# Attention and two expert layers on one core: a separate buffer for the first quad's turned points, and layer-one weight splits at other points of each quad

### What is the reference?

```python
B, N, m, C = 2, 11456, 32, 128            # points, inducing points, channels
h   = mab(inducing, x)                    # softmax(scale * I @ x.T) @ x : pooling over all points
att = mab(x, h)                           # each point attends to the 32 pooled rows
y1  = moe(att.reshape(B*N, C), w1a, w2a)  # top-1 of 8 experts, 128 -> 1024 (ReLU) -> 128
out = moe(y1, w1b, w2b)                   # a second layer of 8 experts, router with modality bias
```

### What was edited?

The ring of places grows from three quads to four. Quad 0 gets the fourth place for itself, and quads 1 to 11 rotate through the other three, so that each of these still waits for the scores of the quad three before it. ScalarE's wait for the DRAM store ahead of quad 3 is dropped. `high_up` moves from the end of a quad's step to just before `exp_points`; `low_up` moves from the end of the step to just after `maxima` and before `accumulate`.

```diff
@@ -38,7 +38,7 @@
 
 
     WARM = 20
-    XR_N, XT_N, STREAMS = 4, 3, 4
+    XR_N, XT_N, STREAMS = 4, 4, 4
 
     TJ, TQ = 4, 125
     CT = TJ * TQ
@@ -233,6 +233,10 @@
 
             return (ups[3], y1)[q % 2]
 
+        def xt_place(q):
+
+            return XT_N - 1 if q == 0 else (q - 1) % (XT_N - 1)
+
         def quad_of(g):
 
             q = next(k for k, gs in enumerate(CHUNKS) if g in gs)
@@ -376,7 +380,7 @@
             for q in range(NQ):
                 if q == 1:
                     sp.wait_ge(s["lo_ready"], STREAMS)
-                    sp.dma_start(XTD, xT[:, 0:STREAMS, :].rearrange("p g n -> p (g n)")).then_inc(s["x_stored"], 16)
+                    sp.dma_start(XTD, xT[:, (XT_N - 1) * STREAMS:XT_N * STREAMS, :].rearrange("p g n -> p (g n)")).then_inc(s["x_stored"], 16)
                 if q >= 1 and q - 1 + XR_N < NQ:
                     sp.wait_ge(s["mixed_in"], q)
                     load_points(q - 1 + XR_N)
@@ -630,12 +634,10 @@
 
             def high_points(g):
                 q, k = quad_of(g)
-                slot = q % XT_N * STREAMS + k
+                slot = xt_place(q) * STREAMS + k
                 act.wait_ge(s["x_transposed"], g + 1)
                 if q >= XT_N:
-                    act.wait_ge(s["scores_done"], q - XT_N + 1)
-                if q == XT_N:
-                    act.wait_ge(s["x_stored"], 16)
+                    act.wait_ge(s["scores_done"], q - (XT_N - 1) + 1)
                 nc.scalar.activation(xT[:, slot, 0:CT], ups[g % 3][:, 0:CT], ACT.Copy, scale=S_X).then_inc(
                     s["hi_ready"], 1)
 
@@ -670,11 +672,11 @@
                     copy_points(q - 1)
                 for g in nxt[0:2]:
                     high_points(g)
+                if 0 <= q - W1B_FROM < NE:
+                    high_up(q - W1B_FROM)
                 exp_points(q)
                 for g in nxt[2:]:
                     high_points(g)
-                if 0 <= q - W1B_FROM < NE:
-                    high_up(q - W1B_FROM)
             copy_points(NQ - 1)
             act.wait_ge(s["dve_setup_steps"], D_MNEG)
             for b in range(NB):
@@ -911,14 +913,14 @@
                 for g in nxt[0:2]:
                     low_points(g)
                 maxima(q)
+                if 0 <= q - W1B_FROM < NE:
+                    low_up(q - W1B_FROM)
                 if q >= 1:
                     accumulate(q - 1)
                 for g in nxt[2:]:
                     low_points(g)
                 if q % QB == TWICE:
                     keep_twice(q)
-                if 0 <= q - W1B_FROM < NE:
-                    low_up(q - W1B_FROM)
                 if q == 0:
                     v.wait_ge(s["pool_setup"], 1)
                 if q == 2:
@@ -1310,7 +1312,7 @@
                 for n, (il, xl) in enumerate(((0, 0), (1, 0), (0, 1))):
                     for k in range(len(CHUNKS[q])):
                         ins = mm(sbank(q)[k * M:(k + 1) * M, 0:CT], ind16[:, il, :],
-                                 xT[:, q % XT_N * STREAMS + k, xl * CT:(xl + 1) * CT], start=n == 0, stop=n == 2)
+                                 xT[:, xt_place(q) * STREAMS + k, xl * CT:(xl + 1) * CT], start=n == 0, stop=n == 2)
                 ins.then_inc(s["scores_done"], 1)
 
             def turn_weights(q):
```

### What does the profiler show before the change?

One profiled execution on the slowest core, in us unless ns is written; L12 is line 12 of the kernel. 1 busy time (PEld: TensorE's weight loads), 2 busy tenths in 40 slices (PEclk: granted clock), 3 DMA queues, 4 the chain that ended last, 5 costly groups with the idle time before them and its releaser, 6 DMA issues.

```text
span 1023.8 us, 27617 instructions
## 1 busy us (share of the span) xinstructions
PE 963.8 (94%) x6388; PEld 499.5 (49%) x6388; DVE 770.3 (75%) x2205; ACT 659.2 (64%) x1606; POOL 345.1 (34%) x564
## 2 busy tenths in 40 slices
PE   7777777999999999999999999999999999999896
PEld 5554333555555555555555555555555555555343
DVE  4786866788788787887887878878878788788563
ACT  4654644667666766676667666666676666667553
POOL 6880022333242343332422433324324333331100
PEclk9788989999999999999999999999999999999999
DMA  8966932212212112122121121221211212211000
GB/s 321 314 231 204 223 73 40 55 41 55 51 36 61 46 45 55 43 52 55 36 61 46 42 57 44 53 53 36 61 46 39 58 45 49 56 37 30 16 22 22
DMA packets 109453, 74.40 MB, mean 73 GB/s; under 512 B 77184, under 2 KB 94120, under 8 KB 108061
## 3 DMA queue, kind: packets, MB, share of 16 engines
q1 hardware_dynamic: 109405, 73.81, 27.2%
HBM read 40.81 MB, written 12.80 MB: 52 GB/s over the span
## 4 chain that ended last, share of the span: by engine, by line
PE 85%; DVE 6%; issue 3%; ACT 3%; DMA 3%; POOL 0%; ACTq 0%; SPq 0%; DVEq 0%; POOLq 0%
PE y L1444 45%; PE up L1470 24%; PE up L1457 8%; PE y L1528 2%; PE TB L1486 1%; DMA x_turned<-GW 1%; PE SM L1498 1%; PE TB L1514 1%; DVE GW L849 1%; DVE W1B L855 1%; DMA GW<-GW 1%; ACT GW L639 1%; DVE GW L974 1%; DVE hlo L999 1%; ACT W1B L657 1%
## 5 line engine op out<-in xcount | busy, mean ns | idle before, releaser
L999 DVE SCALAR_TENSOR_TENSOR hlo<-up,hhi 128x500 f16<-128x500 f32 x736 | 494.6, 672 | 175.7 <-ACT hhi L710 171.8
L710 ACT ACTIVATE hhi<-up 128x500 f16<-128x500 f32 x736 | 430.9, 587 | 215.6 <-PE up L1470 128.8
L1470 PE MATMUL up<-ytb,W1B 128*128 (+1 forms) x1104 | 274.0, 378 | 11.5 <-issue 11.2
L1444 PE MATMUL y<-hhi,W2A 128*128 128x500 f16 x736 | 216.0, 375 | 3.9 <-DVE hlo L999 3.8
L1444 PE MATMUL y<-hhi,GW 128*128 128x500 f16 x736 | 215.4, 374 | 0.8 <-DVE hlo L999 0.4
L1470 PEld LDWEIGHTS up<-ytb,W1B 128*128 x1104 | 108.1, 98 | 146.6 <-issue 36.6
L1457 PE MATMUL up<-E4T,GW 128*128 (+1 forms) x368 | 138.4, 379 | 8.6 <-DMA GW<-GW 8.6
L1444 PE MATMUL y<-hlo,W2A 128*128 128x500 f16 x368 | 137.7, 374 | 0.0
L1444 PE MATMUL y<-hlo,GW 128*128 128x500 f16 x368 | 137.4, 373 | 0.0
L617 POOL TENSOR_TENSOR st<-ss,root 125x4 f32<-125x4 f32 x46 | 47.7, 1037 | 245.0 <-ACT TB L736 245.0
L1444 PEld LDWEIGHTS y<-hhi,W2A 128*128 x736 | 68.7, 97 | 72.0 <-issue 19.3
(11 more groups left out here) (186 smaller groups left out, 1116.7 us busy)
## 6 DMA issues: line engine op xcount, KB each, us to landing
out<-yout SPq DMA_DIRECT2D x46, 250.0 KB
xraw<-in_x SPq DMA_DIRECT2D x42, 250.0 KB
GW<-in_x SPq DMA_DIRECT2D x10, 1024.0 KB, 5.2
wraw<-in_moe_w SPq DMA_DIRECT2D x14, 512.0 KB, 7.3
W1B<-in_moe_w SPq DMA_DIRECT2D x8, 512.0 KB, 8.9
spare<-in_moe_w SPq DMA_DIRECT2D x4, 512.0 KB, 10.9
GW<-GW SPq DMA_DIRECT2D x8, 256.0 KB, 8.0
hhi<-in_moe_w SPq DMA_DIRECT2D x2, 512.0 KB, 6.8
```

Source lines behind the costliest of these rows:

```text
L710: nc.scalar.activation(hhi[:, (u % UP) * CT:(u % UP + 1) * CT], ups[u % UP][:, 0:CT], ACT.Relu).then_inc(s["hi_done"], 1)
L999: nc.vector.scalar_tensor_tensor(hlo[:, o:o + CT], ups[u % UP][:, 0:CT], 0.0, hhi[:, o:o + CT], ALU.max, ALU.subtract).then_inc(s["lo_done ...
L1444: ins = mm(y[:, 0:CT], W[:, bass.ds(woff + (fb * 2 * C + o), C)], h[:, k * CT:(k + 1) * CT], start=opens and fb == 0 and n == 0, stop=fb = ...
L1470: ins = mm(ups[k][:, 0:CT], W1B[:, bass.ds(woff + (wl * F + fb * P), P)], ytb[:, bass.ds(yoff + yl * CW, CT)], start=n == 0, stop=n == 2)
```

### How long did it take before?

| What | us |
|---|---|
| Median of 3 runs | 1027.46 |
| Profiled execution: its own time / its span | 1025.64 / 1023.8 |
| PE busy over the span | 963.8 (94%) |
| DVE busy | 770.3 (75%) |
| ACT busy | 659.2 (64%) |
| POOL busy | 345.1 (34%) |
| 88 to 103 us: PE, DVE, ACT busy of 15 | 12.16, 8.07, 4.84; DMA share 0.40 |
| 103 to 131 us: PE, DVE, ACT busy of 28 | 18.84, 20.55, 15.30; DMA share 1.01 |
| Chain that ended last: PE 85%, DVE 6%, issue 3%, ACT 3%, DMA 3% | of the span |

### What was predicted before the run?

In the pooling stage it took VectorE as a quad's limit, with DMA loads next once the store's wait goes. Store 3 us plus splits 4.5 us gave 7.5 us: 1027.5 - 7.5 = 1020.0 us, range 1016.0 to 1024.2 us.

### What happened to the run time?

The edit saved 1.1% of the run time.

The changed kernel took 1015.88 us (median of 4 runs, 1014.09 to 1016.78) against 1027.35 us before (4 runs, 1026.73 to 1027.82): a ratio of 0.989 with a 95% interval of 0.9866 to 0.9914, 11.5 us less. The forecast was 1020.0 us, with a range of 1016.0 to 1024.2 us.

What follows compares the result with a forecast made beforehand.

Steps and rivals of the forecast that it cites:

- VectorE as the limit of a quad: Pooling stage: VectorE, busy 5.72 us of one quad's 7.04 us period, was taken as the limit.
- The splits' term: Pooling stage: both weight splits fill idle holes, saving 0.8 us or less a period, six of eight quads counted, about 4.5 us.
- The store's term: Pooling stage: ScalarE's 4.24 us wait for quad 0's store goes, full DMA engines give back part, about 3 us remain.
- The product stage and the loop only shift: Behind pooling: product stage and chunk loop start when pooling ends and should only shift.
- The strongest way to be slower: Pooling: late weights or slot, ScalarE's 1.08 us split delays eight exponentials, 8.6 us, near 1036 us; chance of slower 0.04.

Runs made afterwards that it cites:

- both parts: The changed kernel itself run once more, with the first quad's own place and both weight splits moved, against the kernel before: 1014.27 us, ratio 0.9908.

### Why was the prediction right in direction and too small?

**The main cause, stated outright.** VectorE's split of the weights left the place between two quads, where it took 2.1 to 2.7 us in four quads of eight, for the time in which VectorE stood behind ScalarE's exponential. With the two splits moved and nothing else, the kernel took 1018.69 us, 7.0 us less than before (4.8 to 9.5 us by the interval), and five periods in a row, of 6.9 to 8.1 us before, took 4.8 to 5.8 us. With the first quad's own place alone it took 1024.86 us, 0.8 us less, with an interval from 0.2 us more to 3.4 us less.

**VectorE as the limit of a quad: right, though part of its busy time was a wait.** The prediction read it from 5.72 us busy of 7.04 us. Its split took 2.19 us in that quad and takes 1.23 us when GpSimd is quiet, so 0.96 us of the 5.72 were standing, not work. With only ScalarE's split moved, beside the first quad's own place, the pooling stage was as long as with the place alone (70.64 against 70.51 us between the first and the last exponential). With only VectorE's split moved instead the kernel took 1038.34 us, since it then waits 3.56 us for ScalarE's part. ScalarE's move gives nothing by itself and is needed for VectorE's.

**The splits' term, 4.5 us: right mechanism, too small.** The step read: 0.8 us a period, counted for six quads of eight. In the changed kernel's trace the stretch from the exponential of quad 3 to the last one is 7.25 us shorter (46.03 against 53.28 us). The mis-sized number is the 0.8 us. It was the idle time behind the maximum alone and took the split's 2.19 us as a fixed cost. The same trace had the split at 1.23 us in quads where GpSimd was quiet. The rest was VectorE standing for GpSimd's subtraction: with that subtraction left out and the old order kept, the same stretch was 4.3 us shorter, the kernel took 2.8 us less (0.9 to 4.7 us by the interval), and a quad without a collision took 6.08 us instead of 7.04. The new order starts the split at another phase of GpSimd's work, where seven of eight took 1.22 to 1.98 us. Six periods gained 1.0 to 2.4 us each, 9.1 us in all, and two lost 1.8 us: in one a split took 3.08 us, inside a subtraction, and the period grew by 1.33 us, and the last grew by 0.50 us for a reason not looked into. So six of eight, the number that the prediction counted, came out, but by luck: it had loads as the reason, and the loads struck elsewhere. ScalarE's split waited 0.5 to 1.1 us for its weights in the first five quads that carry one, and these still gained.

The Trainium skill, "SBUF — State Buffer", section "SBUF: two separate sides", says that VectorE and GpSimd share one pair of ports under an exclusive lock, held for a whole instruction, for a VectorE operation with two SBUF inputs against a GpSimd operation that reads SBUF. The trace agrees for the subtraction: all splits that began inside one, 20 in the eight traces, ended 1.07 to 1.09 us after its end. It does not agree for the scaling: a split that began 0.13 us into a scaling of 2.77 us was done in 1.98 us, 0.66 us before the scaling ended. All 13 splits that began in the first 0.65 us of a scaling ended 2.11 to 2.12 us after its start, wherever they began, and the seven that began 1.2 us or more into one took 1.23 us. So the scaling held the split up for about its first 0.9 us (2.12 less 1.23, an estimate) and not for the rest.

**The store's term, 3 us: right size in its own stretch, not at the end.** The prediction had 4.24 us go and loads give back a part. In the changed kernel 4.3 us are gained by quad 2 and 2.4 us are left at quad 3, as TensorE waits 2.18 us for points. With the own place alone the stretch between the exponentials was 3.2 us shorter (70.51 against 73.68 us). That they add to the splits' gain is not shown: the stage is 62.19 us long with both parts and 61.98 us with the splits alone. The chain of waits of the changed kernel points to a reason (start us, us, what):

```profile
17.19 9.15 DMA GW<-in_x
...
26.39 1.87 PE up L1301 x8
...
32.30 8.15 DMA wraw<-in_moe_w
40.45 0.02 issue
40.48 0.77 ACT W1B L659
41.25 10.85 DMA wraw<-in_moe_w
```

From 17 to 52 us three loads make up 28 of the 35 us of the chain. With short quads the loads are the limit there. That a place that is free earlier then brings nothing is a reading of this chain and of the two equal stages, not tested by a run of its own. Nor do the totals settle the store's part in the final 11.5 us, as the runs of both parts (0.9908, 0.9882 to 0.9934) and of the splits alone (0.993, 0.9907 to 0.9953) overlap.

**The product stage and the loop only shift: it fits the changed kernel, and is not shown in general.** The loop starts 11.2 us earlier and the median is 11.5 us lower. With the two splits alone the loop starts 12.8 us earlier and the median is 7.0 us lower, and without GpSimd's subtraction these are 8.5 and 2.8 us, so there a part of what the stage gained did not reach the end. The pace within the loop varied from 18.65 to 18.75 us a chunk over the traces of kernels whose loops are the same code, and over 45 chunks that is 4.5 us. It blurs every small difference here; what sets it is open.

**The strongest way to be slower** was that the weights come too late and ScalarE's split, 1.08 us, delays the exponential in each of eight quads. It came true in part, and small. The weights were late in five quads, by 0.5 to 1.1 us. In three of them the exponential started 0.4 to 0.5 us after its other input, the bias that VectorE makes, was ready (35.99 us against 35.59 us in one), about 1.3 us in all, and in the other quads at once. The 2.74 us in which ScalarE had stood idle before the exponential covered the rest.

### What carries over to other kernels?

Compare the durations of the same operation within one trace before summing. An operation that takes 1.2 us in some rounds and 2.1 to 2.7 in others has a second cause, and moving it changes the duration as well as the place. When two engines repeat with the same period, 7.03 us here, look for the operations that hold each other up. And a filler moved into an idle stretch needs its own input there: the same move without ScalarE's half made the kernel 12.7 us slower than before, and even with it weights that landed late held back three exponentials by 0.4 to 0.5 us. Removing a wait ahead of a stretch in which loads set the pace mostly moves the wait.

### What did the runs show of the hardware?

- VectorE's f16 split of 128x1024 stood for GpSimd's subtraction of two SBUF tiles until it ended (3.08 us for an operation of 1.23 us), and so did an operation on 128x8 elements with one SBUF tile as input: 2.15 instead of 0.17 us.
- GpSimd's scaling of one tile held the same split up only at its start: splits that began 0.02 to 0.65 us into it took 2.10 down to 1.47 us and all ended 2.11 to 2.12 us after the scaling's start, and those that began 1.2 us or more into it took 1.23 us. The scaling in turn took 3.52 to 3.75 us instead of 2.77 when it began while a split was under way, and ended 2.62 to 2.65 us after the split's end.
- VectorE's low halves of the points (L849), whose one large input is in PSUM, took 0.66 to 0.68 us in all 43 cases of the stretch read in the trace of before, beside the same GpSimd work.
